# Where the last read of an expert ends: rows read twice and dropped by a flag, against blank rows behind the last row

## What was changed

Pass two's plan lets the last read of an expert end at its last row (or begin at the page's first row, if there are fewer than 256), so the last two reads of an expert overlap. For each pair the plan also computes by how many rows the read was shifted; TensorE spreads these numbers over the partitions, and VectorE writes a flag of one for each row that has been read before. In pass two the flag times 2^17 is added to the row's token, which puts a row read twice out of range. The eight stores of blank rows at the end of pass one are gone; instead the first 256 rows of each page are filled in the greedy stage, by GpSimd's queue, with rows whose token is out of range. At the end of pass one VectorE splits the half of the weights that is ready before it makes the plan, not after it. In the slot table the sum over experts is made of three additions, and the check that a row has an owner is gone; the table holds tokens, not tokens plus one. One small constant more is loaded at the start.

```diff
 Fixed.make
+        step(V.memset(self.away[:, :], 0.0))
+        step(V.memset(self.away[:, TOKEN:ROW], FAR))
...
 greedy_owner, gpsimd
             weights.turned_loads(pool, ins["moe_w2_turned"])
+            for e in range(E):
+                first = pages[e * ARENA:e * ARENA + PAIR, :].rearrange("(q p) w -> p q w", p=P)
+                pool.dma_start(first, fixed.away[:, :].rearrange("p (o w) -> p o w", o=1).broadcast_to([P, 2, ROW])).then_inc(emptied, 16)
             weights.gate_low(pool)
+            pool.wait_ge(emptied, 16 * E)
...
 slot_table, vector
-            step(V.tensor_reduce(slot[:, :], slot_e[:, :, :].rearrange("p e c -> p c e"), AX.X, ALU.add))
-            step(V.tensor_reduce(has[:, :], owner[:, :, :].rearrange("p e c -> p c e"), AX.X, ALU.add))
-            step(V.tensor_scalar(has[:, :], has[:, :], -NOWHERE, NOWHERE, ALU.mult, ALU.add))
-            step(V.tensor_tensor(si[:, :], slot[:, :], has[:, :], ALU.add))
+            step(V.tensor_tensor(four[:, :, :], slot_e[:, 0:H, :], slot_e[:, H:E, :], ALU.add))
+            step(V.tensor_tensor(two[:, :, :], four[:, 0:H // 2, :], four[:, H // 2:H, :], ALU.add))
+            step(V.tensor_tensor(si[:, :], two[:, 0, :], two[:, 1, :], ALU.add))
...
-            step(V.scalar_tensor_tensor(idx[:, :], far[:, :], -1.0, table[:, :], ALU.add, ALU.add))
+            step(V.tensor_scalar(table[:, :], table[:, :], -1.0, None, ALU.add))
+            step(V.tensor_tensor(idx[:, :], far[:, :], table[:, :], ALU.add))
...
 experts_pass, sync of pass one
                 weights.split_loads(sp, 1)
-                plan.blank_pages(sp)
...
 experts_pass, tensor
             pipelined(pe, body)
+            if sort:
+                pe.wait_ge(h_high_done, 2 * NT)
+                plan.broadcast(pe, psh[:, 0, :])
...
 experts_pass, vector, x_factor
-                    V.tensor_scalar(missing[s][:, :], xg[s][:, :, TOKEN], 0.0, FAR, ALU.is_equal, ALU.mult).then_inc(labelled, 1)
-                    dve.wait_ge(labelled, 2 * t + 1)
-                    V.scalar_tensor_tensor(route.out_idx[:, bass.ds(Q * t, Q)], missing[s][:, :], -1.0, xg[s][:, :, TOKEN],
-                                           ALU.add, ALU.add).then_inc(labelled, 1)
-                    dve.wait_ge(labelled, 2 * t + 2)
+                    V.scalar_tensor_tensor(route.out_idx[:, bass.ds(Q * t, Q)], route.out_idx[:, bass.ds(Q * t, Q)], FAR, xg[s][:, :, TOKEN],
+                                           ALU.mult, ALU.add).then_inc(labelled, 1)
+                    dve.wait_ge(labelled, t + 1)
...
 experts_pass, vector, end of pass one
             if sort:
+                weights.low(dve, 1, REFILLED // 4, REFILLED % 4)
                 plan.pairs(dve)
-                weights.split_low(dve, 1, REFILLED)
+                weights.split_low(dve, 1, REFILLED + 1)
+                plan.drop_twice(dve, psh[:, 0, :])
...
 Plan.pairs
-        V.tensor_copy(self.last[:, :], run).then_inc(self.counted, 1)
-        V.memset(self.nothing[:, 0:ROW], 0.0).then_inc(self.blank, 1)
-        dve.wait_ge(self.blank, 1)
+        step(V.memset(zero, 0.0))
+        step(V.scalar_tensor_tensor(last[:, :], run, -float(PAIR), base, ALU.add, ALU.max))
...
-        step(V.scalar_tensor_tensor(route.starts[:, :], stop[:, :], run[:, 0:1], start[:, :], ALU.add, ALU.min))
+        step(V.scalar_tensor_tensor(route.starts[:, :], stop[:, :], last[:, 0:1], start[:, :], ALU.add, ALU.min))
+        step(V.memset(self.ones, 1.0))
+        V.tensor_tensor(self.twice, start[:, :], route.starts[:, :], ALU.subtract).then_inc(self.shifted, 1)
+
+    def broadcast(self, pe, room):
+
+        pe.wait_ge(self.shifted, 1)
+        self.nc.tensor.matmul(room[:, 0:PAIRS2], self.ones, self.twice, start=True, stop=True).then_inc(self.spread, 1)
+
+    def drop_twice(self, dve, room):
+
+        K, route = PAIRS2, self.route
+        dve.wait_ge(self.spread, 1)
+        self.nc.vector.tensor_tensor(route.out_idx[:, :].rearrange("p (k q) -> p k q", q=2),
+                                     route.place[:, :].rearrange("p (o q) -> p o q", o=1).broadcast_to([P, K, 2]),
+                                     room[:, 0:K].rearrange("p (k o) -> p k o", o=1).broadcast_to([P, K, 2]), ALU.is_lt)
```

More of the change, by code:

```diff
@@ L94 @@
 BIG = 1.0e9
-NOWHERE = 1.0e6
 FAR = 2.0 ** 17
@@ L150, in __init__ @@
         self.need, self.needg, self.junk = sb("need", [P, E]), sb("needg", [P, 1]), sb("junk", [P, J])
-        self.reached = sb("reached", [P, J, C], BF16)
+        self.reached, self.away = sb("reached", [P, J, C], BF16), sb("away", [P, ROW])
         self.arrived = sem("fixed_in")
@@ L290, in _ @@
             pool.dma_start(route.base[:, :], ins["base"]).then_inc(route_in, 16)
+            pool.dma_start(route.place[:, :], ins["place"]).then_inc(route_in, 16)
             pool.dma_start(wg[:, :, :], ins["moe_w_gate"].rearrange("(k p) e -> p k e", p=P)).then_inc(route_in, 16)
@@ L510, in _ @@
             last.then_inc(emb_turned, 1)
-            pe.wait_ge(route_in, 16 * 5)
+            pe.wait_ge(route_in, 16 * 6)
             for q in columns_in(-1):
@@ L641, in _ @@
             fixed.make(dve, step)
-            dve.wait_ge(route_in, 16 * 5)
+            dve.wait_ge(route_in, 16 * 6)
             step(V.tensor_copy(route.run[:, :], route.base[:, :]))
@@ L667, in _, with greedy_owner @@
             keep(GROUPS - 1)
-def greedy_owner(nc, lg, ins, owner, weights, gate_w, fixed):
+def greedy_owner(nc, lg, ins, owner, weights, gate_w, fixed, pages):
     C, J = NCOL, RADIX - 1
@@ L710, in greedy_owner @@
         pst = ctx.enter_context(nc.psum_tensor("greedy_pst", [P, 2, C], F32))
-        chain_sem = sem("chain")
+        chain_sem, emptied = sem("chain"), sem("emptied")
         compared, crossed, folded, counted = sem("compared"), sem("crossed"), sem("folded"), sem("counted")
@@ L932, in slot_table @@
         zero, ones, trib, iot, adj = fixed.zero, fixed.ones, fixed.trib, fixed.iota, fixed.shift1
-        slot, has, low, tile = (sb(n, [P, C]) for n in ("slot", "has", "low", "tile"))
+        low, tile = (sb(n, [P, C]) for n in ("low", "tile"))
+        four, two = sb("four", [P, H, C]), sb("two", [P, H // 2, C])
         si, part = sb("si", [P, C], I32), sb("part", [P, C], I32)
@@ L1195, in experts_pass @@
             psr = ps("psr", [P, E, C + 1])
-            plan = Plan(nc, sb, sem, route, hid[0][:, :, :].rearrange("p j t -> p (j t)"), dst)
+            plan = Plan(nc, sb, sem, route, hid[0][:, :, :].rearrange("p j t -> p (j t)"))
         else:
             logit = [sb(f"logit{s}", [P, Q, E]) for s in range(2)]
-            total, missing = ([sb(f"{n}{s}", [P, Q]) for s in range(2)] for n in ("total", "missing"))
+            total = [sb(f"total{s}", [P, Q]) for s in range(2)]
         x_in = [sem(f"x_in{s}") for s in range(2)]
@@ L1650, in __init__ @@
         self.out_idx, self.weight = sb("out_idx2", [P, T2], I32), sb("weight2", [P, T2])
-        self.pair = sb("pair", [1, PAIRS2])
+        self.pair, self.place = sb("pair", [1, PAIRS2]), sb("place", [P, 2])
         self.experts, self.starts = sb("experts2_sb", [1, PAIRS2], I32), sb("starts2", [1, PAIRS2], I32)
 class Plan:
-    def __init__(self, nc, sb, sem, route, nothing, pages):
-        self.nc, self.route, self.pages, self.nothing = nc, route, pages, nothing
+    def __init__(self, nc, sb, sem, route, nothing):
+        self.nc, self.route, self.nothing = nc, route, nothing
         K = PAIRS2
@@ L1665, in __init__ @@
         self.ge, self.part = nothing[0:1, ROW:ROW + K * (E - 1)], nothing[0:1, ROW + K * (E - 1):ROW + 2 * K * (E - 1)]
[L1666 to L1679, removed]
+        self.ends, self.start, self.stop, self.last = sb("ends", [1, K]), sb("first_row", [1, K]), sb("stop", [1, K]), sb("last", [1, E])
+        self.ones, self.twice = nothing[0:1, E:E + P], nothing[0:1, E + P:E + P + K]
+        self.chain, self.shifted, self.spread = sem("plan_chain"), sem("plan_shifted"), sem("plan_spread")
     def pairs(self, dve):
@@ L1689, in pairs @@
         ge, part, ends, start, stop = split(self.ge), split(self.part), self.ends, self.start, self.stop
-        V.tensor_copy(self.last[:, :], run).then_inc(self.counted, 1)
-        V.memset(self.nothing[:, 0:ROW], 0.0).then_inc(self.blank, 1)
-        dve.wait_ge(self.blank, 1)
-        zero = self.nothing[0:1, 0:E]
+        zero, last = self.nothing[0:1, 0:E], self.last
+        step(V.memset(zero, 0.0))
+        step(V.scalar_tensor_tensor(last[:, :], run, -float(PAIR), base, ALU.add, ALU.max))
         step(V.tensor_tensor(n_e[:, :], run, base, ALU.subtract))
@@ L1701, in pairs @@
         step(V.tensor_tensor(dfirst[:, :], first[:, 1:E], first[:, 0:E - 1], ALU.subtract))
-        step(V.tensor_tensor(dlast[:, :], run[:, 1:E], run[:, 0:E - 1], ALU.subtract))
+        step(V.tensor_tensor(dlast[:, :], last[:, 1:E], last[:, 0:E - 1], ALU.subtract))
```

(5 more changed lines are left out.)

## What the kernel has to compute

```python
y = irfft(rfft(x) * (filt_r + 1j * filt_i))        # 9984 rows x 256
# first expert layer: greedy by logit, at most N // E = 1248 rows per expert
out1[assigned == e] = relu(y[assigned == e] @ w1[e]) @ w2[e]
# second: argmax of normalised logits, any number of rows per expert
out2[idx == e] = gate[idx == e, None] * (relu(out1[idx == e] @ w1_[e]) @ w2_[e])
```

## Where the time went without the edit

| | |
|---|---|
| median of three runs | 1833.29 us (1828.93 to 1834.04) |
| the profiled execution | 1838.78 us, span 1836.9 us |
| TensorE (matmul) busy | 1424.3 us, 78% |
| VectorE busy | 1087.6 us, 59% |
| ScalarE busy | 665.1 us, 36% |
| GpSimd busy | 342.6 us, 19% |
| mean granted TensorE clock | 0.835 |

### One profiled run, no edit

How to read it: one execution, slowest core, us unless ns; L and a number is a source line. 1 busy time by engine, 2 the same in 40 slices (tenths; PEclk the granted TensorE clock), 3 DMA queues, 4 the chain that set the end, 5 groups by cost and what they waited for, 6 DMA issues and landing times. The chain is left out here.

```text
span 1836.9 us, 35584 instructions
## 1 busy us (share of the span) xinstructions
PE 1424.3 (78%) x11222; PEld 1155.1 (63%) x11223; DVE 1087.6 (59%) x2930; ACT 665.1 (36%) x1025; POOL 342.6 (19%) x429
## 2 busy tenths in 40 slices
PE   5588899431433345669999999997399999999997
PEld 1133467321322234658888888886299999999996
DVE  1134333562777777946666777777466665666653
ACT  2122222454110110014555555555244444444442
POOL 2000000000000000023444443443022222222222
PEclk9789999555555555569999999999699999999998
DMA  8867655887222220021111232323311111111110
GB/s 227 253 215 224 189 190 189 290 282 255 89 92 77 84 92 24 0 74 30 47 50 47 89 90 85 91 88 104 108 46 48 52 47 46 43 49 49 45 41 4
DMA packets 96891, 190.39 MB, mean 104 GB/s; under 512 B 10687, under 2 KB 57734, under 8 KB 96575
## 3 DMA queue, kind: packets, MB, share of 16 engines
q1 hardware_dynamic: 80860, 145.41, 25.2%
q0 software_dynamic: 15952, 43.92, 7.5%
HBM read 135.37 MB, written 56.28 MB: 104 GB/s over the span
## 5 line engine op out<-in xcount | busy, mean ns | idle before, releaser
L1381 PE MATMUL two_psh<-two_xT,up_high 128*128 128x256 f16 x1472 | 360.7, 275 | 0.9 <-DVE two_xT L1550 0.9
L1398 PE MATMUL two_psy<-down_high,two_hT 128*128 x1472 | 360.0, 273 | 0.8 <-DVE two_hT L1541 0.8
L1398 PE MATMUL one_psy<-down_high,one_hT 128*128 (+1 forms) x1280 | 317.2, 276 | 0.6 <-DVE one_hT L1541 0.6
L1381 PE MATMUL one_psh<-one_xT,up_high 128*128 128x256 f16 x1280 | 316.0, 275 | 0.8 <-DVE one_xT L1550 0.8
L1381 PE MATMUL two_psh<-two_xT,up_low 128*128 128x256 f16 x736 | 202.0, 274 | 0.0
L1398 PE MATMUL two_psy<-down_low,two_hT 128*128 x736 | 200.6, 273 | 0.0
L1398 PE MATMUL one_psy<-down_low,one_hT 128*128 (+1 forms) x640 | 176.7, 276 | 0.0
L1381 PE MATMUL one_psh<-one_xT,up_low 128*128 128x256 f16 x640 | 176.1, 275 | 0.0
L747 PE MATMUL greedy_psx<-fixed_reached,greedy_best_open 128*88 128x77 bf16 (+1 forms) x672 | 67.7, 272 | 128.4 <-DVE fixed_reached L810 128.4
L1541 DVE TENSOR_TENSOR two_hT<-two_hid,two_hT 128x1024 f16<-128x1024 f32 x92 | 112.4, 1222 | 84.6 <-ACT two_hT L1445 84.6
L1444 ACT ACTIVATE two_hid<-two_psh 128x1024 f32<-128x1024 f32 x92 | 93.1, 1012 | 176.2 <-PE two_psh L1381 176.2
(11 more groups left out here) (299 smaller groups left out, 2590.3 us busy)
## 6 DMA issues: line engine op xcount, KB each, us to landing
stage<-in_moe_w SPq DMA_DIRECT2D x64, 1024.0 KB, 5.5
two_xg<-x_scratch SPq DMA_DIRECT2D x46, 265.0 KB, 2.8
spec_zr<-z_scratch SPq DMA_DIRECT2D x40, 256.0 KB, 6.5
u_scratch<-spec_ur SPq DMA_DIRECT2D x40, 256.0 KB, 5.7
z_scratch<-spec_go SPq DMA_DIRECT2D x42, 240.0 KB
spec_come<-u_scratch SPq DMA_DIRECT2D x42, 240.0 KB
spec_come<-in_x SPq DMA_DIRECT2D x42, 234.0 KB
y_scratch<-spec_go SPq DMA_DIRECT2D x42, 234.0 KB
```

The lines of the kernel that those rows point to most:

```text
L1381: last = nc.tensor.matmul(psh[:, j, :], weights.up[a][:, bass.ds(e, 1), k * F + j * P:k * F + (j + 1) * P].rearrange("p o f -> p (o f)"), ...
L1398: last = nc.tensor.matmul(psy[:, q, 0:W], hT[s][:, a, j, q * P:(q + 1) * P], weights.down[b][:, bass.ds(e, 1), j, 0:W], start=(j == 0 and ...
```

## Expected

Two serial stretches were taken to count in full: the join of the passes, with TensorE idle, and VectorE's slot table; TensorE bounds pass two. 1833.3 - 9.3 (join) - 2.9 (slot table) = 1821 us, within 1816 to 1827.

## Measured

New time over old: 0.9917, so faster.

The changed kernel took 1817.44 us (median of six runs, 1815.25 to 1819.71), the kernel before on the same chips 1831.7 us: a ratio of 0.9917, 95% interval 0.9902 to 0.9931.

A forecast was written before the change was run, and what follows sets the result against it.

The forecast's parts named there:

- the end of pass one: Join of the two passes: without the blank stores VectorE ends last, first read of pass two 9.3 us earlier.
- The rival, that only the stores counted: Join, in the follow-ups: new order worth nothing; 14.8 us without stores, 23.6 us with them; no chance given.
- the last weights staged: Join: last load issued behind the split at about 1282.5, takes 5.9 us, data there about 1289.8, ScalarE done at 1292.
- VectorE done: Join: plan ends near 1290.5, then four splits of 1.24 us and flags of some 0.3 us, about 1295.8.
- the read: First read of pass two, at the end of the join: near 1296.7 instead of 1305.98.
- VectorE would end last: Join: with the blank stores taken out, what ends last is VectorE, at about 1295.8.
- The slot table: Serial VectorE chain: 4.0 us of sums and scaling give way to two additions, 0.52 and about 0.3 us; 2.9 saved.
- the extra step at the end: Slot table: one added VectorE step of 0.24 us, counted within the 2.9 us saved.
- What moved elsewhere: Greedy stage: the blank stores, on GpSimd's queue, should finish under the last phase.
- these stores come back on the path: Case against: eight stores end on the greedy stage's path, the join's 13.7 us come back, about 1835 us.
- Pass two: Pass two: as many pairs read, TensorE bounds it, one small VectorE step less per pair moves nothing.

## Looking back

### Why the prediction was right

The change was forecast to make the kernel faster by 12 us, to 1821, and took 14.3 us off (1831.7 to 1817.44; by the ratio 12.6 to 18.0).

**The main cause: the end of pass one waits for less.** TensorE stands still between the two passes (31.9 us before the change), so whatever ends last there counts in full. From the last slots of pass one to the first read of pass two it was 23.62 us and is 14.81: 8.8 us, where 9.3 were forecast. Two things held that stretch side by side. SyncE issued eight stores of blank rows (7.9 us) behind the last weight load and waited 5.8 us more for them; VectorE made the plan of pass two before it split a waiting half of the weights, and so started the last load 6.5 us later than it does now. With the stores gone but the old order of plan and split, the stretch was 18.17 us; with the new order but the stores kept, 18.97; with both 14.81. Alone they save 5.4 and 4.7 us, together 8.8 and not 10.1: the new order also brings the stores forward, since they queue behind the last load, and with both changes a third engine, GpSimd, sets the end. The rival, that only the stores counted, would have given 14.8 and 23.6 us.

**Its steps.** The forecast had the last weights staged 7.4 us after the last slots (1289.8 against 1282.4 in the times of before), VectorE done 13.4 us after them and the read 14.3 us after them. Measured after the change: 7.45, 13.2 and 14.8. The half microsecond that it missed is an engine that it didn't count. It held that VectorE would end last. GpSimd did, 0.75 us after VectorE: behind its last scatter of pass one it ends the block with an instruction DRAIN of 4.30 us, which ended 13.9 us after the last slots. Before the change that was at 12.8 us and hidden behind the stores. From GpSimd's end to the read it is 0.90 us, as was forecast from the end of SyncE's wait before.

**The slot table.** A sum over eight experts as a reduction over a strided view took 1.85 us, twice, the second time for the check that a row has an owner. Without the check, and with additions of 352 and 176 elements a partition for the sum, the stretch to the last addition takes 0.93 us in place of 4.01: 2.1 us of that are the check, 1.0 the additions. With the extra step at the end 2.9 us were forecast, and the stretch got 2.86 us shorter. With these steps of the slot table alone changed the kernel took 1829.88 us against 1831.82, ratio 0.9989 (0.9974 to 1.0004): the trace shows the gain, the times alone would not have.

**What moved elsewhere cost almost nothing, as forecast.** The eight stores were now issued by GpSimd in the sixth of the search's seven phases, and landed in the seventh. Their issue in the trace of the changed kernel (durations min, median, max in ns, first and last start in us) and the time to landing:

```profile
L742 POOL DMA_DIRECT2D x_scratch<-fixed_away x8: 707/710/724, 664.7 to 669.6; - x8
...
DMA to landing us min/median/max: 6.9/9.3/10.2
```

The last is there at about 680 us, and GpSimd's next step begins at 731.8. The phase in which they are issued took 55.04 us against 54.77 before: 0.27 us. That these stores come back on the path, which would have brought the time to about 1835, did not happen.

**The term that was missing: about 2 us from where tiles lie.** The sum held only the work that the diff changes, and 11.7 us (8.8 and 2.9) is less than the 14.3 that were measured; the time stayed within the range all the same. The new constant of 8 bytes a partition moved every tile behind it in SBUF by 32 bytes. The weight scan loads 32 MB through two staging tiles; with those at a multiple of 256 it took 128.9 to 129.6 us in three kernels, with those 32 bytes past a multiple of 64 131.5 to 135.4 us in four. The kernel before with an unused tile of 8 bytes and nothing else took 1828.03 us against 1833.27, ratio 0.9971 (0.9958 to 0.9985). Its traced scan accounts for about 2 of these 5.2 us (interval 2.7 to 7.7); whether other transfers gain as well is open. With the tiles of the changed kernel moved on by 32 bytes more, the kernel took 1820.18 us, near the forecast, but its interval overlaps that of the changed kernel (ratios 0.9908 to 0.9949 and 0.9902 to 0.9931). The search waits for the scan: VectorE stood 22.2 to 26.0 us for it in the four kernels of the one group and 19.6 to 20.4 in the three of the other, so the scan's end is on the path.

The Trainium skill, in "DMA: Bandwidth & Descriptors", section "How a descriptor splits into AXI transactions", says that when a descriptor does not start at a multiple of 256 bytes, its first transaction starts at the multiple below, and the bytes before the start are fetched but unused; it tells this of reads. Here it is the destination in SBUF that moved. The measurement goes the same way (2 of some 130 us less at a multiple of 256), but no run shows transactions, so that this is the cause is not shown.

**Pass two.** It was forecast to be unmoved, since TensorE bounds it. The three kernels with the new code took 515.8 to 516.1 us there. Of four with the old code, two took 516.2 and 516.8 us, and the other two 518.0 and 518.3: in these TensorE's granted clock fell back after its first rise, to 0.58 and 0.57 over some 4 us, and in the others it stayed at 1.00. That is 2 us in the pair of profiles, and no part of the forecast; whether the change has a share in it is open.

### What to carry to other kernels

At a barrier between stages, list every engine's last wait with its time, not only the longest: here stores ended 5 us behind VectorE, removing either arm alone gave 5.4 and 4.7 us of the 8.8 that both gave, and then GpSimd's end stood 0.75 us behind VectorE's. Where a short load waits for an engine that is busy with small steps, put the step that frees the load's buffer first. And when a change adds a small tile, look whether large DMA targets behind it moved: a pad of 8 bytes is a control that costs one run.

### What was not expected of the hardware

- With the staging tiles at a multiple of 256 bytes in SBUF a scan of 32 MB took 128.9 to 129.6 us (three kernels), with them 32 past a multiple of 64 it took 131.5 to 135.4 us (four); ScalarE's waits for its loads were 72.1 to 72.9 us and 74.5 to 78.8 us.
- Eight stores of 265 KB each took 13.7 us from the first issue to the end of the wait (7.9 us of issue, then 5.8 us), 5.2 us past VectorE's end at 1299.9. With the new order of plan and split their issue took 9.1 us.
- The instruction DRAIN with which GpSimd ends pass one took 4.30 us in all seven traces. What it does in that time no run shows.
